# A fused attention, routed experts and gated layer on one core: one activation table requested earlier, 28 constant transpositions after the sort, expert weights read as pieces of one tensor

### What is the reference?

```python
# 1: linear attention with a complex decay per channel, over the steps of each head
mag = sqrt(a_re*a_re + a_im*a_im); scale = min(mag, 0.999) / (mag + 1e-6)
S = (a_re + i*a_im) * scale * S + outer(k, v);  y[t] = q[t] @ real(S)
# 2: eight experts; each token goes to the one with the largest logit
e = argmax(x @ w_gate + modality_bias[modality_id]); p = softmax(...)[e]
out = p * (relu(x @ w1[e]) @ w2[e])            # w1: 384 x 1024, w2: 1024 x 384
# 3: a dense gated layer with 1536 inner columns
out = (silu(x @ w_gate2) * (x @ w_val)) @ w_out
```

### Which lines change?

Three edits.

1. On ACT, `ln_exp_tables()` is called ahead of `square_im(0)` and `ln_re(0)`, not behind them.
2. On PE, behind the 24 matmuls of the sort, 28 transpositions of the constant `ident` into an unused part of PSUM (bank 5), which nobody reads.
3. The host lays w1 and w2 out as `w_pieces` (expert, piece, 128 partitions, 768 numbers), so a piece is 128 contiguous rows of 3072 bytes. `load_weights` issues one transfer where it issued two (one of 384 runs of 512 bytes, one of 128 runs of 1536 bytes); the bytes are the same, and ACT waits for 16 instead of 32.

```diff
-    NE = w1.shape[0]
-    FE = w1.shape[2]
-    FC = FE // P
+    NE, FC = w_pieces.shape[0:2]
+    BUSY = 28
...
-                at = w_raw[:, w % RAW]
-                sp.dma_start(at[:, 0:KC * P].rearrange("p (k f) -> p k f", k=KC),
-                             w1_v[:, ds(e, 1), :, f * P:(f + 1) * P].rearrange("p o k f -> p (o k) f")
-                             ).then_inc(s_wr[w % RAW], 16)
-                sp.dma_start(at[:, KC * P:PIECE],
-                             w2_v[:, ds(e, 1), f, :].rearrange("p o d -> p (o d)")).then_inc(s_wr[w % RAW], 16)
+                sp.dma_start(w_raw[:, w % RAW], w_pieces[ds(e, 1), f].rearrange("o p n -> p (o n)")).then_inc(s_wr[w % RAW], 16)
...
+            ln_exp_tables()
             square_im(0)
             ln_re(0)
-            ln_exp_tables()
             ln_mag2(0)
...
-                act_e.wait_ge(s_wr[w % RAW], 32 * (w // RAW + 1))
+                act_e.wait_ge(s_wr[w % RAW], 16 * (w // RAW + 1))
...
             last.then_inc(s_ids, 1)
+            for i in range(BUSY):
+                nc.tensor.transpose(psum[:, 5, 0:P], ident[:], ident[:])
...
+    rows_in = np.asarray(moe_w1).reshape(e, d // 128, 128, f // 128, 128).transpose(0, 3, 2, 1, 4).reshape(e, f // 128, 128, d)
+    w_pieces = np.concatenate([rows_in, np.asarray(moe_w2).reshape(e, f // 128, 128, d)], axis=-1)
```

More of the change, by code:

```diff
@@ L3, with build @@
 from contextlib import ExitStack
-def build(nc, q, k, v, a_re, a_im, q_rows, k_rows, v_rows, a_re_rows, a_im_rows, modality_id, moe_w_gate, modality_bias, w1, w2,
+def build(nc, q, k, v, a_re, a_im, q_rows, k_rows, v_rows, a_re_rows, a_im_rows, modality_id, moe_w_gate, modality_bias, w_pieces,
           w_gate, w_val, w_out, out):
@@ L392, in x_tile @@
             return xg[:, slot, i] if i < TG else xg_last[:, slot]
-        w1_v = w1.rearrange("e (k p) f -> p e k f", p=P)
-        w2_v = w2.rearrange("e (c p) d -> p e c d", p=P)
         def more_groups(eng, total, t, before, body):
@@ L2116 @@
     from concourse.bass_utils import run_bass_kernel_spmd
+    e, d, f = moe_w1.shape
+    rows_in = np.asarray(moe_w1).reshape(e, d // 128, 128, f // 128, 128).transpose(0, 3, 2, 1, 4).reshape(e, f // 128, 128, d)
+    w_pieces = np.concatenate([rows_in, np.asarray(moe_w2).reshape(e, f // 128, 128, d)], axis=-1)
     ins = {"q": q, "k": k, "v": v, "a_re": a_re, "a_im": a_im, "modality_id": moe_modality_id,
-           "moe_w_gate": moe_w_gate, "modality_bias": moe_modality_bias, "w1": moe_w1, "w2": moe_w2,
+           "moe_w_gate": moe_w_gate, "modality_bias": moe_modality_bias, "w_pieces": w_pieces,
            "w_gate": moe2_w_gate, "w_val": moe2_w_val, "w_out": moe2_w_out}
```

### Where does the old version spend its time?

How to read it: one execution, slowest core, us unless ns; L and a number is a source line. 1 busy time by engine, 2 the same in 40 slices (tenths; PEclk the granted TensorE clock), 3 DMA queues, 4 the chain that set the end, 5 groups by cost and what they waited for, 6 DMA issues and landing times.

```text
span 983.0 us, 15493 instructions
## 1 busy us (share of the span) xinstructions
PE 922.0 (94%) x5986; PEld 880.3 (90%) x5986; DVE 560.0 (57%) x960; ACT 376.2 (38%) x538; POOL 185.4 (19%) x207
## 2 busy tenths in 40 slices
PE   2699999999959999999999999999999999999996
PEld 0577888888849999999999999999999999999995
DVE  6999787755555666666654544444454544445442
ACT  8998897846343444444441111111111111111111
POOL 7236253532753111100000010100101010010101
PEclk9899999999959999999999999999999999999999
DMA  5555432120368987766511010100001010000000
GB/s 176 140 184 162 85 98 67 33 59 3 129 215 279 327 245 239 239 193 190 172 48 51 1 49 1 49 1 25 25 2 47 1 49 1 25 25 1 25 1 24
DMA packets 94262, 90.57 MB, mean 92 GB/s; under 512 B 27599, under 2 KB 89311, under 8 KB 94180
## 3 DMA queue, kind: packets, MB, share of 16 engines
q1 hardware_dynamic: 83044, 62.92, 21.5%
q0 software_dynamic: 4288, 14.18, 4.2%
q10 hardware_dynamic: 6848, 12.39, 3.8%
HBM read 69.72 MB, written 19.72 MB: 91 GB/s over the span
## 4 chain that ended last, share of the span: by engine, by line
PE 86%; ACT 5%; DVE 2%; issue 2%; DMA 2%; POOL 1%; SPq 0%; POOLq 0%; ACTq 0%; DVEq 0%
PE psum L2083 30%; PE psum L2095 15%; PE psum L2034 10%; PE psum L2047 10%; PE psum L1786 4%; PE psum L1795 4%; PE psum L1831 2%; PE psum L1776 2%; PE psum L1812 2%; PE psum L1834 2%; PE psum L1765 1%; PE psum L1767 1%; ACT L1384 1%; PE psum L2004 1%; DMA group_work<-in_w 1%
## 5 line engine op out<-in xcount | busy, mean ns | idle before, releaser
L2083 PE MATMUL psum<-xT_parts,w_parts 128*128 128x384 f32 x1728 | 318.5, 337 | 1.5 <-DVE xT_parts L1357 1.5
L2083 PEld LDWEIGHTS psum<-xT_parts,w_parts 128*128 128x128 f32 x1728 | 303.9, 188 | 1.8 <-issue 1.8
L1366 DVE TENSOR_TENSOR group_work<-group_work,psum 128x384 f32<-128x384 f32 x96 | 53.3, 555 | 234.9 <-ACT group_work L1743 234.9
L1743 ACT ACTIVATE group_work<-psum 128x384 f32<-128x384 f32 x96 | 47.2, 492 | 364.1 <-PE psum L2083 359.6
L2095 PE MATMUL psum<-w_parts,act_parts 128*128 128x384 f32 x864 | 168.0, 338 | 1.6 <-DVE act_parts L1373 1.6
L2095 PEld LDWEIGHTS psum<-w_parts,act_parts 128*128 128x128 f32 x864 | 152.3, 188 | 4.3 <-DVE act_parts L1373 4.3
L639 POOL DMA_INDIRECT out<-group_work,sorted_id x24 | 23.4, 977 | 535.3 <-ACT group_work L1750 530.4
L2034 PE MATMUL psum<-xT_parts,expert_parts 128*128 128x400 f32 x576 | 118.3, 350 | 1.3 <-DVE expert_parts L1308 1.3
L2047 PE MATMUL psum<-act_parts,expert_parts 128*128 128x400 f32 x576 | 114.9, 343 | 0.0
L2034 PEld LDWEIGHTS psum<-xT_parts,expert_parts 128*128 128x128 f32 x576 | 104.9, 190 | 1.6 <-DVE expert_parts L1308 1.4
L2047 PEld LDWEIGHTS psum<-act_parts,expert_parts 128*128 128x128 f32 x576 | 104.9, 188 | 0.2
(11 more groups left out here) (201 smaller groups left out, 1055.2 us busy)
## 6 DMA issues: line engine op xcount, KB each, us to landing
group_work<-in_w SPq DMA_DIRECT2D x128, 192.0 KB, 3.4
yT_scratch<-group_work ACTq DMA_DIRECT2D x8, 600.0 KB, 6.0
arena<-in_q_rows SPq DMA_DIRECT2D x24, 192.0 KB, 3.6
arena<-in_k_rows SPq DMA_DIRECT2D x24, 192.0 KB, 3.9
arena<-in_v_rows SPq DMA_DIRECT2D x24, 192.0 KB, 3.7
x_scratch<-x_all SPq DMA_DIRECT2D x24, 192.0 KB, 1.9
group_work<-yT_scratch SPq DMA_DIRECT2D x8, 576.0 KB, 3.8
xs_scratch<-group_work POOLq DMA_DIRECT2D x7, 576.0 KB, 4.9
```

The lines of the kernel that those rows point to most:

```text
L1366: link(nc.vector.tensor_tensor(sig[:, w % 2, :], sig[:, w % 2, :], psum[:, w % 2, 0:GW], ALU.mult))
L2083: last = nc.tensor.matmul(psum[:, b, 0:GW], wt[:, i, k, f * P:(f + 1) * P], x_p[:, j, g % 2, k, 0:GW], start=(k == n == 0), stop=(k == KC ...
```

### What were the times without the change?

| what | value |
|---|---|
| time, three runs | median 985.26 us (984.2, 985.26, 986.14) |
| the profiled execution | 984.72 us, its span 983.0 us |
| PE busy | 922.0 us (94%) |
| DVE, ACT, POOL busy | 560.0, 376.2, 185.4 us (57%, 38%, 19%) |
| moved | 90.57 MB, mean 92 GB/s |

### What did the forecast say?

PE was taken to bound the kernel (86% of the chain), with gains only where it stands or runs slowly. Edits 1, 2, 3 saved 2.26, 0 and 0.55 us: 985.26 - 2.81 = 982.4 us, range 980.5 to 984.8.

### Did it help?

About level: a run takes 0.39% less time than it did.

The changed kernel takes 980.85 us (median of 5 runs, 979.49 to 983.11) against 985.26 us (984.2 to 986.53): ratio 0.9961, 95% interval 0.9943 to 0.9979, so 2.1 to 5.6 us less. The forecast was 982.4, its range 980.5 to 984.8. The forecast's time also started high: the same kernel before was measured again beside the experiments, 95 runs in three groups with medians of 984.07 to 984.28 us, 1 us under the 985.26 that the forecast counted down from.

A forecast was written before the change was run, and what follows sets the result against it.

The forecast's parts named there:

- The term of 2.26 us: Front, ACT: without two table loads `ln_mag2` starts at 7.24 instead of 9.50; bounds 1.3 and 2.56 us.
- everything behind hangs on this chain: Front: later work and loads follow the ACT chain, so its 2.26 us saving is handed on to the sort.
- the front hides less: Rival, first 49 us: clock changes or a transfer give back half of edit 1's gain; 983.9 us, 15%.
- The table rival: Rival, ACT front: each removed load takes a second stretch of its length with it; 4.8 us gain, 979.9 us, 2%.
- the signs that I had named: Profile after: up 0 and up 1 in some 3.3 us, PE idle about 2.3 us before up 5, among others.
- rival C: Rival in the experiments: edit 2's transpositions carry a gain of 1.5 us; no chance given.
- 0.55: Edit 3 on piece 5's chain before up 5: transfer 0.25 plus gathers 0.3 us; bounds 0.1 to 1.4.
- (a): Transfer of piece 5: one transfer with longer rows saves 0.25 us; bounds 0.1 and 0.8.
- gains little: Piece 5's issue, 0.58 us earlier, was said to gain little because 0.6 MB of rows are queued ahead.
- (b): POOL's gathers: second issue takes 1.53 us where others take 0.94; 0.3 us saved, bounds 0 and 0.6.
- PE's gain counts after all: Rival at up 5: piece 5 comes so early that PE doesn't wait; 981.6 by the bounds, or 980.2 us; 12%.
- The slower rival: Rival at up 5: PE stands 2.3 us, the clock falls and costs 3.4 us; 985.9 us, 8%.

The follow-up runs named there:

- the repeat: The changed kernel run once more, unchanged, beside the kernel before: 980.58 us (9 runs) against 984.10, ratio 0.9961.
- tile transpositions: Eight more constant transpositions behind each of the first two gathered tiles, against the changed kernel: 982.36 us; with piece 5 also issued right behind piece 4: 981.05 us.
- the twins with the pause filled: Changed kernel plus 14 transpositions of zeros in PE's attention pause: 981.28 us, ratio 0.9973; the same without edit 2: 981.67 us, ratio 0.9968.

### Why was the prediction right, and where it was off?

**Edit 1: the mechanism right, the size 0.2 us off.** `ln_mag2` waits for DVE, as stepped through. The term of 2.26 us measured 2.08: in 11 traces with the edit PE's first sum starts between 12.90 and 13.02, in 3 without it between 14.97 and 15.12. The step that failed is "everything behind hangs on this chain": PE's program begins with a wait for 15 of POOL's constants (`pe.wait_ge(s_pc, POOL_REC)`), the last of which ends at 12.86. I had named what is late next on DVE and not looked at PE's own first wait. From the trace before alone it would have passed: there the last constant ends at 12.19, ahead of 14.99 - 2.26 = 12.73, where the forecast puts the sum. With the edit POOL itself became slower: its two instructions at 10.25 take 1.85 us instead of 1.20, while DVE works from 8.92 to 11.7, where before it stood until 11.11. It cost 0.11 us; the rest is data that landed 0.06 us later and rounding of the steps.

At like clock the gain reaches the sort whole: 280.81 to 278.86, 278.90 and 278.64 with 6.8 us at half clock near 44, 279.20 to 277.28 with 3.4 to 3.5 us. That is 1.9 to 2.2 us. The rival "the front hides less" is not excluded by this, though. In two of the eleven traces with edit 1 the full clock came only at 37.1, and `sorted_id` is written at 280.59 and 280.57, as late as without the edit. None of the three traces without edit 1 has that, which is too few to tell whether the earlier start brings it; and edit 1 alone gave 1.4 us between the medians. The table rival is excluded (a drain of the size of the load, after the Trainium skill, "ScalarE: Activation LUTs", What ACT_TABLE_LOAD costs): two loads gave 2 us at the first sum and not near 5.

**Edit 2: right, zero, as far as the traces go.** The clock rose while PE ran the transpositions, or right at their end, in all nine traces that have them: between 280.2 and 284.1 us, and at 286.3 in the one whose sort ended at 280.57. In the five without them it rose at 291.6 to 293.3. The Trainium skill ("TensorE: Matmul & The Clock Gate", Part 4) says of transpose mode that it doesn't count as busy for the clock. The trace lists these transpositions as MATMUL and doesn't show whether they ran in that mode; as issued here, they do count. What I had not seen is that the pauses between the gathered tiles can take the clock away again: of the seven traces with edit 2 and no transpositions between the tiles it fell again in four, between 287.0 and 289.7, and held in three. So the signs that I had named came true in part: up 0 and up 1 took 3.61 us with the clock held and 5.15 where it fell, for some 3.3 forecast, and PE stood 1.45 and 0.19 us before up 5, for 2.3. One of my signs of being wrong, piece 5 over 1.5 us sooner against the sort, was met in the repeat (25.67 to 23.87) and not in the first trace (25.67 to 24.66).

Either way up 5 gains nothing. With edit 3 and piece 5 in its place it starts 26.24 us behind `sorted_id` on average in the four traces with edit 2 (and no tile transpositions), and 26.27 in the three without. The times alone say less. Edits 1 and 3 gave 0.9974 and the changed kernel 0.9961, the twins with the pause filled 0.9968 without and 0.9973 with it, edit 2 alone 0.9991. These put edit 2 at 1.3, -0.5 and 0.9 us, each good to between 1.3 and 2 us: together they don't exclude zero, and they don't firmly exclude rival C's 1.5 us either.

**Edit 3: the mechanism right, the term mis-sized.** Piece 5 is rounded 25.35 to 26.19 us behind `sorted_id` in three traces without the edit (mean 25.74), and 23.87 to 25.18 in the eight that have it with piece 5 in its place (mean 24.43): 1.3 us where I had 0.55, near my bound of 1.4. (a) From the issue of the rows to the rounding of piece 5 it took 7.07, 6.49 and 7.99 us without and 5.72 to 7.07 with it, means 7.18 and 6.24: 0.94 us for which I had 0.25, bound 0.8. Of these, 0.56 us pass before the last issue of the piece, which I had said "gains little"; from that issue to the rounding it is 5.50 and 5.12 us, 0.38 apart and near my 0.25. Which of the earlier issue, the higher rate and the smaller share of other transfers made the 0.94 stays open, as said above. (b) The rows are issued 18.60, 18.86 and 18.20 us behind `sorted_id` without, 17.94 to 18.56 with it, means 18.55 and 18.19: 0.37 us, near the 0.3 forecast, though 18.20 shows that it comes without the edit at times. POOL's second gather issue went from 1.53 to 0.96 us in the changed kernel, while its first went from 1.23 to 1.65. The slow one is each time the one beside which DVE takes a low part: 0.96 us from 283.19 in the kernel before, and 1.85 us for two pieces from 279.59 in the changed one, done before the second issue begins. Over all traces the second issue takes 0.96 us in the ten in which DVE doesn't work beside it, and 1.03, 1.05, 1.19 and 1.53 us in the four in which it does, for 0.20, 0.22, 0.36 and 0.70 us.

Up 5 moved from a mean of 27.63 (three traces) to 26.32 (the same eight), 1.3 us. **The sum** is then 2.0 + 1.3 = 3.3 us, against the forecast 2.81 and the measured 3.8 (0.9961 of 985.26; interval 2.1 to 5.6) and 3.5 between the medians of the repeat. The forecast was too small by edit 3, partly offset by edit 1. The time of 980.85 lies 1.5 us under the 982.4 forecast and close to the range's lower end of 980.5; about 1 us of that is the high start of 985.26, and that the range held it owes something to its width.

**The rival "PE's gain counts after all"** had 981.6 and 980.2 us, and by the time alone it fits better than the forecast. The traces speak against it: piece 5 moved by 1.3 us, not the 2.85 that it asked for, and up 5 is the same with and without edit 2. **The slower rival** didn't occur in the changed kernel, whose idle time was 0.19 and 1.45 us, and did in the trace with sixteen more transpositions and 2.55 us.

**Where the spread comes from.** With edit 1 `sorted_id` is written at 277.1 to 277.3 us in four traces: three with the full clock from 33.4 us or earlier until shortly before the sort, and one with 3.5 us at half clock near 44, which cost nothing there against the other three. It is written at 278.6 to 278.9 in four traces with 6.8 us near 44 and in one with 3.4 us at 69.7, and at 280.6 in the two that were slow until 37.1. Without edit 1 it is 279.20 with 3.4 us near 44 and 280.81 with 6.8. At the dense layer the profiled execution of the changed kernel lost 1.3 us, 0.5 by the longer pause and some 0.8 by the half clock behind it. Each execution draws its own set, which is why one profile can mislead by 1.5 us either way, and why the places were compared and not the ends. What decides it in a given execution stays open: the same pause brought the fall in some executions and not in others. So does the question whether a filled pause pays on the whole: with the pause at 38 us filled, none of four traces had half clock near 44, where nine of ten had it before, but one was slow until 37.1 and fell at 71.2, one fell at 69.7, and no variant beat the changed kernel (980.58 beside 981.03 and 981.05; 981.28 and 982.07 with the pause filled).

### What carries over to other kernels?

Work put on an engine to keep its clock up is worth the wait that ends last behind it: look for the transfer that this engine meets next, and if that one is bound elsewhere, the faster engine only stands longer, which can cost the clock it was to save. When a transfer stands on the chain, count when its last issue stands in the queue and what else is carried before it is complete, not only its own bytes. Compare rates over the time in which the engines are full; a mean over a stretch that begins empty hid a difference of 14% here. And when a chain moves up by 2 us, list the first wait of each engine's program as well as the waits along the chain, and what the moved work now runs beside.

### What did the runs show of the hardware?

- Transpositions of a constant, 28 in 4.7 to 6.1 us, brought the full clock back while they ran or right at their end, in nine traces of nine: at half clock they start every 0.21 us, at full clock every 0.11.
- Pauses of PE and half clock behind them: near 40 us, nine pauses of 2.3 to 3.3 us were followed by it, those of 2.14 and 1.65 us were not. Ahead of the dense layer it followed five of six pauses of 1.79 to 1.97 us and none of seven of 1.46 to 1.75. Ahead of up 5 it followed 2.55 us and neither 2.09 nor 1.45. In four traces of seven it came with no single pause over 0.81 us, between the gathered tiles.
- A piece of 0.39 MB in one transfer of 3072-byte runs against two transfers of 512- and 1536-byte runs: with the engines full, 385 against 338 GB/s in one pair of traces, 367 against 335 on average. The size of the runs was not changed by itself.
- The second gather issue on POOL took 0.96 us with DVE idle beside it (ten traces) and 1.03 to 1.53 us with DVE subtracting 128x768 numbers for 0.20 to 0.70 us of it (four).
- A table load of 1.28 us is followed by the next function 0.01 to 0.02 us later, with no drain to be seen.
